# Expert weights loaded after the first block of the group ahead, and norms spread during the last tile, in an attention and MoE kernel

### What does this kernel compute?

```python
# attention: B=4, H=8, S=768, D=48
f = 1.0 / (1.0 + np.exp(-f_logit))
for t in range(S):
    state = f[:, :, t, :, None] * state + np.einsum('bhd,bhe->bhde', k[:, :, t], v[:, :, t])
    y[:, :, t] = np.einsum('bhd,bhde->bhe', q[:, :, t], state)
x = y.transpose(0, 2, 1, 3).reshape(B * S, H * D)
# experts: E=8, F=1024
xn = x / (np.linalg.norm(x, axis=-1, keepdims=True) + 1e-06)
en = expert_emb / (np.linalg.norm(expert_emb, axis=-1, keepdims=True) + 1e-06)
logits = xn @ en.T / tau
expert_idx = np.argmax(logits, axis=1)
probs = np.exp(logits - logits.max(-1, keepdims=True)); probs /= probs.sum(-1, keepdims=True) + 1e-09
for e in range(E):
    mask = expert_idx == e
    out[mask] = probs[mask, e][:, None] * (np.maximum(x[mask] @ w1[e], 0.0) @ w2[e])
# second network: F=1536
return ((out @ w_a) * (out @ w_b)) @ w_out
```

### What was edited?

On the sync engine, the load of w1 for group j also waits until the first of the 8 `up` blocks of group j-1 is done, and the six loads of w_ab follow the weights of groups 2 to 7 where they followed those of groups 1 to 6. In the last tile of the attention, the norms of the embeddings are spread differently: ScalarE puts norm + 1e-6 on a diagonal, TensorE's matmul with ones spreads it before the last tile's products with its scores (it was after two further steps), ScalarE copies it to SBUF, and VectorE takes the reciprocal of all of it; before, VectorE took the reciprocal first and made the diagonal. The flag of the range test uses bank 6 where it used bank 7.

```diff
@@ -52,6 +52,7 @@
     H2 = LAG + 1
     MIDDLE = TOKENS // 2
     EARLY = TILES - B
+    assert 2 + C <= FULL
     assert wab_in.shape[1] == C * F2
 
     ctx = ExitStack()
@@ -187,7 +188,7 @@
     place = sb("place", [P, TILES], i32)
     place_low = sb("place_low", [P, TILES], i32)
     kT = [sb(f"kT{b}", [P, HP, P]) for b in range(B)]
-    for name, shape in dict(emb2=[P, HP * P], embn=[P, 4], emb3=[P, HP, 2, 64], diag=[P, E]).items():
+    for name, shape in dict(emb2=[P, HP * P], embn=[P, 4], emb3=[P, HP, 2, 64], diag=[P, E], norm8=[P, E], inv8=[P, E]).items():
         r[name] = sb("r_" + name, shape)
     assert cursor[0] <= yT_at + 4 * KM * (TOKENS + T)
 
@@ -231,7 +232,8 @@
     emb_loaded = sem("emb_loaded")
     emb_norm = sem("emb_norm")
     embT_done = sem("embT_done")
-    emb_squared, emb_ready, inv_ready, inv_done = map(sem, ("emb_squared", "emb_ready", "inv_ready", "inv_done"))
+    emb_squared, emb_ready, norms_ready, norms_spread, norms_kept = map(
+        sem, ("emb_squared", "emb_ready", "norms_ready", "norms_spread", "norms_kept"))
     zero_written = sem("zero_written")
 
     f_loaded = [sem(f"f_loaded{b}") for b in range(B)]
@@ -416,6 +418,7 @@
         def load_weights(j):
             ev = sp_eng.value_load(tile_expert[0:1, bass.ds(j, 1)], min_val=0, max_val=E - 1)
             sp_eng.wait_ge(w1l, j * PAIRS)
+            sp_eng.wait_ge(up_done, j * FB1 - FB1 + 1)
             sp_eng.dma_start(w1_raw[:, :, :].rearrange("p k n -> p (k n)"),
                              w1_in[bass.ds(ev * P, P), :]).then_inc(w1_loaded, 16)
             for i in range(PAIRS):
@@ -426,10 +429,11 @@
         def load_wab(c):
             sp_eng.dma_start(wab_raw[:, bass.ds(c, 1), :].rearrange("p c n -> p (c n)"), wab_in[:, bass.ds(c * F2, F2)]).then_inc(wab_loaded, 16)
 
-        with sp_eng.Fori(1, 1 + C) as j:
+        load_weights(1)
+        with sp_eng.Fori(2, 2 + C) as j:
             load_weights(j)
-            load_wab(j - 1)
-        with sp_eng.Fori(1 + C, NT) as j:
+            load_wab(j - 2)
+        with sp_eng.Fori(2 + C, NT) as j:
             with sp_eng.If(j < used):
                 load_weights(j)
 
@@ -616,11 +620,16 @@
                     if last and b == 0:
                         act.wait_ge(emb_squared, 1)
                         act.activation(r["embn"][0:E, 1:2], r["embn"][0:E, 0:1], ACT.Sqrt).then_inc(emb_norm, 1)
+                        act.wait_ge(emb_norm, 1)
+                        act.activation(r["diag"][0:E, :], ident[0:E, 0:E], ACT.Copy, scale=r["embn"][0:E, 1:2], bias=1e-6 / E).then_inc(norms_ready, 1)
                         act.wait_ge(y_kept, TILES - 2)
                         for m, of in ((TILES - 2, low_banks), (TILES - 1, sums)):
                             act.wait_ge(y_done, m + 1)
                             act.wait_ge(xz_done, m - 1)
                             act.activation(yt[m % 2][:, :, :, :].rearrange("p i j t -> p i (j t)"), of[:, :, 0:2 * P], ACT.Copy).then_inc(y_kept, 1)
+                            if m == TILES - 2:
+                                act.wait_ge(norms_spread, 1)
+                                act.activation(r["norm8"][:, :], bank[7][:, 448:448 + E], ACT.Copy).then_inc(norms_kept, 1)
 
         chunk(0, first=True)
         with act.Fori(1, C) as c:
@@ -870,19 +879,20 @@
             from_state(2, low_banks)
             pair_scores(TILES - 1, 3)
             pe.wait_ge(range_ready, 1)
-            pe.wait_ge(x_ready, TILES - 2)
-            pe.matmul(bank[7][:, 511:512], ones[:, :], safe[:, :], start=True, stop=True).then_inc(range_done, 1)
+            pe.wait_ge(grown, TILES - 3)
+            pe.matmul(bank[6][:, 511:512], ones[:, :], safe[:, :], start=True, stop=True).then_inc(range_done, 1)
             from_scores(TILES - 2, 2, C, low_banks)
             pe.wait_ge(state_ready, TILES)
             pe.wait_ge(y_kept, TILES - 2)
             from_state(3)
+            pe.wait_ge(norms_ready, 1)
+            pe.wait_ge(x_ready, TILES - 2)
+            pe.matmul(bank[7][:, 448:448 + E], ones[0:E, :], r["diag"][0:E, :], start=True, stop=True).then_inc(norms_spread, 1)
             from_scores(TILES - 1, 3, C)
             pe.wait_ge(grown, TILES - 3)
+            pe.wait_ge(steep_ready, 1)
             rows_and_logits(TILES - 3, 1, last_xz[1])
-            pe.wait_ge(y_kept, TILES - 1)
-            pe.wait_ge(inv_ready, 1)
-            pe.matmul(bank[0][:, 0:E], ones[0:E, :], r["diag"][0:E, :], start=True, stop=True).then_inc(inv_done, 1)
-            pe.wait_ge(steep_ready, 1)
+            pe.wait_ge(norms_kept, 1)
             rows_and_logits(TILES - 2, 2, last_xz[2])
             rows_and_logits(TILES - 1, 3, last_xz[3])
 
@@ -1070,12 +1080,6 @@
             flat = r["emb3"][0:E, :, :, :].rearrange("p a h d -> p (a h d)")
             dve.tensor_tensor_reduce(r["emb2"][0:E, :], flat, flat, 1.0, 0.0, ALU.mult, ALU.add, r["embn"][0:E, 0:1]).then_inc(emb_squared, 1)
 
-        def inverse_norms():
-            dve.wait_ge(emb_norm, 1)
-            link(dve.tensor_scalar(r["embn"][0:E, 2:3], r["embn"][0:E, 1:2], 1e-6, None, ALU.add))
-            link(dve.reciprocal(r["embn"][0:E, 3:4], r["embn"][0:E, 2:3]))
-            dve.tensor_scalar(r["diag"][0:E, :], ident[0:E, 0:E], r["embn"][0:E, 3:4], None, ALU.mult).then_inc(inv_ready, 1)
-
         dve.wait_ge(const_ready, FOR_DVE)
 
         def over(ap, shape):
@@ -1091,7 +1095,7 @@
             some = slice(low, high)
             three = [P, high - low, E]
             products = r["zn"][:, some, :]
-            then(dve.tensor_tensor(products, r["z"][:, some, :], over(row(bank[0][:, 0:E]), three), ALU.mult))
+            then(dve.tensor_tensor(products, r["z"][:, some, :], over(row(r["inv8"][:, :]), three), ALU.mult))
             then(dve.tensor_reduce(r["m"][:, some], products, AX.X, ALU.max))
             then(dve.tensor_tensor(r["d"][:, some, :], products, over(col(r["m"][:, some]), three), ALU.subtract))
 
@@ -1180,13 +1184,13 @@
             outputs(TILES - 3, 1)
             mask(TILES - 1, 3)
             dve.wait_ge(range_done, 1)
-            dve.tensor_scalar(steep[:, :], bank[7][:, 511:512], P - 0.5, None, ALU.is_lt).then_inc(steep_ready, 1)
+            dve.tensor_scalar(steep[:, :], bank[6][:, 511:512], P - 0.5, None, ALU.is_lt).then_inc(steep_ready, 1)
 
         def finish_tiles():
-            inverse_norms()
             dve.wait_ge(const_ready, SETUP)
             dve.wait_ge(z_kept, EARLY)
-            dve.wait_ge(inv_done, 1)
+            dve.wait_ge(norms_kept, 1)
+            link(dve.reciprocal(r["inv8"][:, :], r["norm8"][:, :]))
             best_first(0, EARLY, link)
             logits(TILES - 3, last_xz[1])
             logits(TILES - 2, last_xz[2])
```

### What does the profiler show before the change?

One profiled execution on the slowest core, in us unless ns is written; L12 is line 12 of the kernel. 1 busy time (PEld: TensorE's weight loads), 2 busy tenths in 40 slices (PEclk: granted clock), 3 DMA queues, 4 the chain that ended last, 5 costly groups with the idle time before them and its releaser, 6 DMA issues.

```text
span 833.5 us, 14426 instructions
## 1 busy us (share of the span) xinstructions
PE 813.1 (98%) x5400; PEld 739.7 (89%) x5401; DVE 364.4 (44%) x599; ACT 320.3 (38%) x606; POOL 140.4 (17%) x206
## 2 busy tenths in 40 slices
PE   5999998979999999999999999999999999999998
PEld 4999987979999999998888888888888888888887
DVE  6788877845454554455532232132132223222221
ACT  5677765435453444444431221131222222222221
POOL 4444440412323232100000100010010001000001
PEclk9999999899999999999999999999999999999999
DMA  9777752574645455320000100010010001000001
GB/s 216 182 206 194 200 178 68 129 280 138 210 155 186 129 182 170 103 76 0 1 1 1 39 0 1 1 39 1 0 39 1 1 1 38 1 1 10 28 1 39
DMA packets 32572, 67.57 MB, mean 81 GB/s; under 512 B 12145, under 2 KB 21390, under 8 KB 31374
## 3 DMA queue, kind: packets, MB, share of 16 engines
q1 hardware_dynamic: 28174, 55.93, 23.0%
q0 software_dynamic: 4352, 11.04, 4.0%
HBM read 57.48 MB, written 9.48 MB: 80 GB/s over the span
## 4 chain that ended last, share of the span: by engine, by line
PE 96%; DVE 2%; issue 1%; ACT 0%; DMA 0%; POOL 0%; DVEq 0%
PE low_banks L1014 18%; PE scores L1014 18%; PE sums L1021 9%; PE high_banks L1021 9%; PE sums L968 8%; PE low_banks L957 7%; PE scores L957 6%; PE high_banks L968 4%; PE scores L803 3%; PE sums L819 3%; PE high_banks L792 2%; PE low_banks L778 2%; PE sums L810 2%; PE low_banks L786 1%; PE high_banks L830 1%
## 5 line engine op out<-in xcount | busy, mean ns | idle before, releaser
L564 POOL DMA_INDIRECT out<-out_sb,placed x24 | 23.3, 969 | 469.3 <-ACT out_sb L749 463.4
L1014 PE MATMUL low_banks<-x_hi,wab_lo 128*128 128x512 f32 x216 | 84.7, 392 | 0.0
L1014 PE MATMUL scores<-x_hi,wab_lo 128*128 128x512 f32 x216 | 84.7, 392 | 0.0
L1014 PE MATMUL low_banks<-yT_lo,wab_hi 128*128 128x512 f32 x216 | 84.6, 392 | 0.0
L1014 PE MATMUL scores<-yT_lo,wab_hi 128*128 128x512 f32 x216 | 84.6, 392 | 0.0
L1014 PE MATMUL low_banks<-x_hi,wab_hi 128*128 128x512 f32 x216 | 84.0, 389 | 0.0
L1014 PE MATMUL scores<-x_hi,wab_hi 128*128 128x512 f32 x216 | 84.0, 389 | 0.0
L1413 DVE TENSOR_TENSOR h<-low_banks,a_sb 128x512 f32<-128x512 f32 x36 | 24.9, 692 | 132.6 <-ACT a_sb L732 132.6
L1413 DVE TENSOR_TENSOR h<-scores,a_sb 128x512 f32<-128x512 f32 x36 | 24.9, 692 | 130.4 <-ACT a_sb L732 118.0
L732 ACT ACTIVATE a_sb<-low_banks 128x512 f32<-128x512 f32 x36 | 21.5, 597 | 138.0 <-PE low_banks L1014 138.0
L732 ACT ACTIVATE a_sb<-scores 128x512 f32<-128x512 f32 x36 | 21.5, 597 | 134.7 <-PE scores L1014 134.7
(11 more groups left out here) (229 smaller groups left out, 1872.5 us busy)
## 6 DMA issues: line engine op xcount, KB each, us to landing
w_raw<-in_w SPq DMA_DIRECT2D x8, 1536.0 KB
w_raw<-in_w SPq DMA_DIRECT2D x32, 384.0 KB
tok<-in_tok SPq DMA_DIRECT2D x48, 192.0 KB, 3.3
qk_all<-in_chan SPq DMA_DIRECT2D x48, 192.0 KB, 3.4
xd<-xst SPq DMA_DIRECT2D x24, 192.0 KB, 1.9
wab_raw<-in_wab SPq DMA_DIRECT2D x6, 768.0 KB, 6.7
wout_raw<-in_wout SPq DMA_DIRECT2D x1, 1536.0 KB, 6.6
wout_raw<-in_wout SPq DMA_DIRECT2D x1, 768.0 KB, 4.4
```

The source lines that it names most:

```text
L564: pool.indirect_dma_start(out=out, out_offset=bass.IndirectOffsetOnAxis(ap=placed[:, u * B + t, 0:1].bitcast(i32), axis=0), in_=out_sb[:, ...
L1014: last_op = pe.matmul(bank[2 * i + m][:, :], w[:, KM * m + k, cols], moving, start=(k == 0 and w is wab_hi and x is not None), stop=(k == ...
```

### How long did it take before?

| | |
|---|---|
| time, median of 3 runs | 834.02 us (833.98 to 834.56) |
| the profiled execution's own time | 834.8 us |
| its span in the profile | 833.5 us |
| mean granted TensorE clock | 0.994 |
| TensorE matmul busy | 813.1 us, 98% of the span |
| VectorE, ScalarE, GpSimd busy | 44%, 38%, 17% |
| chain that ended last | TensorE 96%, VectorE 2%, issue 1% |
| transfer engines (DMA), mean | 81 GB/s; 280 GB/s from 167 to 188 us |
| first product with the norms (L1094), VectorE | starts at 132.58 us, after 0.88 us idle for the norms' matmul (L884) |
| the two logits after it (L1119) | from 133.65 us |

### Did it help?

New time over old: 0.9954, so close to no change.

The kernel after takes 830.46 us (829.77 to 830.71, six runs), the kernel before 834.27 us (833.41 to 834.97) beside it: a ratio of 0.9954, 95% interval 0.9941 to 0.9967, or 3.8 us less (2.8 to 4.9). The prediction was 828.6 us with a range of 827.4 to 831.9; the time lies inside it, nearer its upper end.

A forecast was written before the change was run, and what follows sets the result against it. TensorE, busy 98% of the span, was taken to bound the kernel. From 834.0 us, 5.3 between groups 0 and 1 and 0.1 for the norms were subtracted, giving 828.6 us, with a range of 827.4 to 831.9.

The forecast's parts named there:

- TensorE bounds the kernel, only its idle stretches can be won, and the longest is the hole between groups 0 and 1.: Whole kernel: TensorE busy 98% of the span; the longest idle stretch, after group 0, costs 6.24 us with its slow matmuls.
- the feared slower path: Groups: idle stretch stays, w1 sent inside each delays code or weights 0.6 us in seven groups, 838 us; chance of slower 0.05.
- It is a fetch of code over full transfer engines.: Between groups 0 and 1: the 4.39 us idle stretch is TensorE's code being fetched over full transfer engines, not missing data.
- At the loop's first way back.: End of group 0: the code fetch behind the 4.39 us comes where the group loop first goes back.
- Both w1 for group 2 and w_ab crowd it out.: Around 183 us: both loads fill the transfer engines; moving both should leave these idle just before 183 us.
- 5.3 us are won there: the whole, or all but a bare fetch of 1 to 2 us.: Between groups 0 and 1: 6.2 us if the stall goes entirely, 4.2 to 5.2 with a bare fetch left; 5.3 taken.
- the clock's price: Group 1's first 18 matmuls: 4.97 us against 3.12 for the next 18, 1.85 us put down to a lowered clock.
- The clock stays up.: After the idle stretch, 188 to 190 us: the clock, granted at 0.56 before, is no longer lowered; 1.85 us at stake.
- 0.1 us by the norms.: Last attention tile: norms leave the stretch between two row products; VectorE waited 0.88 us, then waits for logits; 0.1 us counted.
- The weights still come in time.: Expert groups: a group lasts about 26 us and w2 for group 2 already left at 192.73 us, so no weights arrive late.

### Why was the prediction right about the time and wrong about half of the mechanism?

The main cause of the 3.8 us: the first of the loads of w_ab, the second network's weights (0.75 MB), is sent one group later and no longer stands in the transfer queues ahead of a 16 KB block of TensorE's code that is needed between expert groups 0 and 1, where TensorE stands idle ("the hole"). With the w_ab loads alone moved a group later the kernel took 831.8 us against 834.63 (ratio 0.9964, 0.995 to 0.9978). The code transfer started 0.3 us after group 0's end before, and 1.1 us ahead of it after; TensorE resumed 2.99 and 3.05 us after the transfer's end. That takes the hole from 4.39 to 2.90 us.

A second code transfer behind the first shows the queue at work within single profiles. Where w1 for group 2 came between the two, as in the kernel before, the second started 3.9 to 5.1 us after the first one's end (four profiles), elsewhere 2.0 to 2.2 us (eight); TensorE doesn't wait for that one.

The sum from the two traces: 1.49 us of hole, 1.56 us by which the next 18 matmuls run faster since the clock stays up (4.81 and 3.25 us; granted 0.56 and 0.59 in the four us after the resumption before, 1.00 after), and 0.37 us of the norms, together 3.4 us of 3.8. The spans differ by 4.5 us, but 1.0 us of that lies in the attention before anything that the change touches: from the first tile's scores to the last's, single executions took 115.0 to 116.3 us, in no order of old and new norms. One span against one span therefore can't settle a microsecond in this kernel; terms from one stage, as the hole, can.

Step by step, each step of the prediction in short:

- "TensorE bounds the kernel, only its idle stretches can be won, and the longest is the hole between groups 0 and 1." Right. From the 19th matmul after the hole to the last group's end both traces took 189.3 us, and the second network 451.8 us in both. So the feared slower path, w1 sent inside each group and costing 0.6 us in each of seven, doesn't show either.
- "It is a fetch of code over full transfer engines." Right. In twelve profiles with such a hole TensorE resumed 2.84 to 3.06 us after the end of one 16 KB code transfer, whatever else ran. The early w_ab load divides them. The four with it (the kernel before; the kernel with the added wait ahead of w1's load alone; with the norms alone; with an empty first turn of a loop around the expert stage) have the transfer 0.3 to 0.6 us behind the group's end and a hole of 4.4 to 4.6 us, the eight without it 0.8 to 2.1 us ahead of it and a hole of 1.9 to 3.1 us. In the last of the four the load that still ran ahead of the code was w1 for group 2, sent 4.7 us before that profile's late end of group 0.
- "At the loop's first way back." Wrong. With the first group written out ahead of the loop the hole stayed (2.40 us), with no way back at that place. With the two variants of the group's code (384 and 432 columns) swapped it went, and waits of 3.19 and 2.18 us came where group 0 is entered, against 0.84 us before that; with one variant alone it went altogether. So it is the first jump forward over the variant that isn't taken, into a block that isn't there. A variant has 156 matmuls and as many weight loads; with the waits and branches between them, at 64 bytes each, that is some 1.3 blocks of 16 KB to be jumped over, and 2.6 for the loop with both.
- "Both w1 for group 2 and w_ab crowd it out." Half wrong. With the added wait ahead of w1's load alone the time was 834.61 us against 834.63, and the kernel after without that wait took 831.15 against 834.46, no different from the kernel after. w1 for group 2 was sent at 183.38 us, after group 0's end and, if the code is asked for 2.1 us ahead of it as in the quietest case, after that too. That 253 and 393 GB/s ran through the hole was no evidence that they were in the way: with that wait alone 6 and 8 GB/s ran there, and the hole was 4.62 us. What is queued ahead counts, and the rows for that were the stretches before the hole. Here the forecast had luck: the change held both parts, and of the wait on w1 alone the same reasoning expected 2.5 to 3.1 us and got none.
- "5.3 us are won there: the whole, or all but a bare fetch of 1 to 2 us." This is the term that was mis-sized: 3.05 us were won. Part of it was the clock's price, taken as 1.85 us and measured as 1.56: the first 18 matmuls of a group take 3.40 us against 3.12 at full clock too. The hole kept 2.90 us, since even with little traffic the code comes late: with half of group 1's weights held back as well it was still 1.90 us. The transfer takes 1 us and TensorE 3 us more, and in the quietest case it started 2.1 us before group 0's end: -2.1 + 1.0 + 3.0 = 1.9. If the code is asked for at that point in every kernel, an estimate that no trace can check, it stood in the queue for 1.0 us in the kernel after and for 2.4 us in the kernel before.
- "The clock stays up." Right for the kernel after. In all four profiles with a hole of 4.4 us or more the 18 matmuls after it took 4.7 to 5.9 us, in all with 3.02 us or less 3.2 us. With 3.11 us (w_ab alone) they took 4.8, at a granted clock of 0.54 to 0.61. One profile of each is too few to say more.
- "0.1 us by the norms." 0.37 us in the trace; alone they gave 1.0 us (0.3 to 1.8). Small and in the right direction: VectorE does wait for the next logits, 0.63 us.
- "The weights still come in time." Right: no wait for weights appears in any later group.

The Trainium skill, "Runtime: NRT & Kernel Launch", section "Instruction fetch mechanics", says that code is fetched in blocks of 16 KiB over a DMA queue and that a taken branch to a block outside the engine's window stalls it until the block is there. The trace agrees with both: 16 KB transfers on queue 8, and the hole at such a jump. The page puts the engine's window at two pages; the trace doesn't agree there, since the loop, 2.6 blocks long, ran seven more turns without a 16 KB transfer.

What stays open: which blocks TensorE keeps. The loop ran on without a further fetch in it, yet when an empty turn ahead of it had already jumped to its end and back, the hole stayed at 2.46 us and a second one of 2.47 us came before group 0. Open too is what else the norms may have given beyond 0.37 us, and why a hole of 3.11 us lowered the clock and one of 3.02 us did not, with one profile of each.

### What carries over to other kernels?

An idle stretch of TensorE that is put down to nothing and comes once is worth a look at the code queue: find the 16 KB transfer that ends ahead of the resumption (here 3 us, at other jumps 1.2 to 2.1), and see what was queued ahead of it, not what runs beside it. A big load just before the first jump over an unused branch costs more than it seems; send it later, or arrange the branches so that the code taken runs straight on. Arranging them is no gain by itself: with the variants swapped the wait only moved to the loop's entry, and the time was 834.58 us. And try each part of a change alone: here the part named first, the wait on w1, did nothing that shows, and the one named second 3.0 of the 3.8 us.

### What did the hardware show that was not expected?

- A steady time from code to work at this jump: 2.84 to 3.06 us from the end of a 16 KB transfer, itself 0.9 to 1.4 us long, to the first matmul, in twelve profiles. It isn't the same at every jump: behind the empty turn matmuls resumed 2.1 us after a transfer's end (two profiles), and with the variants swapped, on entering group 0, 1.7 and 1.2 us after one.
- Code that is run in a straight line over 17 such blocks cost no wait; one jump over 1.3 blocks cost 1.9 to 4.6.
- A hole of 3.11 us was followed by a lowered clock (0.61 and 0.54 granted) and one of 3.02 us was not; the 18 matmuls after it took 4.79 and 3.23 us. It is one profile of each.
- A jump to a loop's end and back, made ahead of time to bring its code in, cost a wait of 2.47 us and did not spare the later one of 2.46 us.
